# Attention scores and value outputs inside a dense stage: half of the heads with swapped token halves, products cut to 64-row tiles, state products issued one step later

**Trace summary.** The page is one execution under the profiler, slowest core; times in us unless marked ns, Lnnn a source line. Parts: engine busy times, 40 slices in busy tenths (PEclk is TensorE's granted clock), DMA queues, the critical chain, the costliest instruction groups (busy, mean ns, idle before and its releaser), DMA issues.

```text
span 850.7 us, 19729 instructions
## 1 busy us (share of the span) xinstructions
PE 836.2 (98%) x7825; PEld 727.9 (86%) x7825; DVE 509.5 (60%) x1123; ACT 319.0 (37%) x523; POOL 176.1 (21%) x139
## 2 busy tenths in 40 slices
PE   6999999999999999999999999999999999999996
PEld 4777887888777887788777888899999999999996
DVE  7868645444455354534543445359979777887771
ACT  3523231113211131113111322347557766677661
POOL 3323113322333033402320201002111101111010
PEclk9999999999999999999999999999999999999998
DMA  8553301321112113111100104237997668766700
GB/s 314 177 201 114 114 1 59 98 77 38 59 59 77 40 41 114 59 59 39 59 23 2 38 1 180 119 119 255 341 394 258 229 257 335 259 251 255 287 19 19
DMA packets 23858, 115.70 MB, mean 136 GB/s; under 512 B 3340, under 2 KB 9536, under 8 KB 18160
## 3 DMA queue, kind: packets, MB, share of 16 engines
q1 hardware_dynamic: 19696, 100.14, 32.4%
q0 software_dynamic: 3520, 9.87, 3.1%
q10 hardware_dynamic: 576, 4.72, 1.6%
HBM read 101.63 MB, written 14.16 MB: 136 GB/s over the span
## 4 chain that ended last, share of the span: by engine, by line
PE 95%; DVE 3%; DMA 1%; issue 0%; POOLq 0%; SPq 0%; ACT 0%; DVEq 0%
PE bank L1623 35%; PE bank L1670 7%; PE bank L1672 6%; PE bank L1671 6%; PE bank L1745 5%; PE bank L1743 5%; PE bank L1744 5%; PE bank L1704 3%; PE bank L1708 3%; PE bank L1709 3%; PE bank L1710 3%; PE bank L1562 3%; PE bank L1530 2%; PE bank L1488 1%; PE bank L1556 1%; PE bank L1705 1%
## 5 line engine op out<-in xcount | busy, mean ns | idle before, releaser
L1239 DVE TENSOR_TENSOR PP<-SG,bank 128x512 f32<-128x512 f32 (+1 forms) x78 | 49.9, 647 | 205.9 <-issue 125.2
L1623 PE MATMUL bank<-X1H,WH 128*128 128x512 f32 x432 | 168.7, 391 | 0.0
L1623 PE MATMUL bank<-X1L,WH 128*128 128x512 f32 x432 | 168.0, 390 | 0.2 <-DVE X1L L1062 0.2
L1623 PE MATMUL bank<-X1H,WL 128*128 128x512 f32 x432 | 168.0, 390 | 0.0
L788 ACT ACTIVATE SG<-bank 128x512 f32<-128x512 f32 x72 | 43.0, 597 | 238.9 <-PE bank L1623 238.9
L702 ACT ACTIVATE AH<-PP 128x512 fp32r<-128x512 f32 (+1 forms) x78 | 46.1, 598 | 162.0 <-DVE PP L1239 162.0
L1623 PEld LDWEIGHTS bank<-X1H,WH 128*128 128x128 f32 x432 | 81.0, 188 | 17.8 <-issue 1.1
L1623 PEld LDWEIGHTS bank<-X1H,WL 128*128 128x128 f32 x432 | 81.0, 188 | 17.3 <-DVE WL L1056 0.3
L1623 PEld LDWEIGHTS bank<-X1L,WH 128*128 128x128 f32 x432 | 81.1, 188 | 17.1 <-DVE X1L L1062 0.7
L1242 DVE TENSOR_TENSOR AL<-PP,AH 128x512 fp32r<-128x512 f32 (+1 forms) x78 | 62.8, 812 | 50.9 <-ACT AH L702 50.9
L1670 PE MATMUL bank<-AH,WH 128*128 128x512 f32 (+1 forms) x234 | 92.1, 393 | 0.0
(11 more groups left out here) (239 smaller groups left out, 1803.6 us busy)
## 6 DMA issues: line engine op xcount, KB each, us to landing
W_EVEN<-w SPq DMA_DIRECT2D x20, 1536.0 KB, 8.2
W_ODD<-w SPq DMA_DIRECT2D x18, 1536.0 KB, 7.3
RK_IN<-unit_rk SPq DMA_DIRECT2D x19, 736.0 KB, 4.3
V_IN<-unit_v SPq DMA_DIRECT2D x20, 448.0 KB, 3.4
STG<-w_dense ACTq DMA_DIRECT2D x4, 1152.0 KB, 5.5
XG_ODD<-store SPq DMA_DIRECT2D x9, 394.0 KB, 8.2
store<-PAD SPq DMA_DIRECT2D x8, 394.0 KB, 4.7
STG<-w_dense SPq DMA_DIRECT2D x2, 1152.0 KB, 9.1
```

The source lines that it names most:

```text
L1239: return tt(PP[:, part], SG[:, part], VALUE_PS[:, part], ALU.mult)
L1623: last = mm(bank_[:, :], lhs[:, f, m, k * P:k * P + P], rhs[:, k, :], start=(x == 0), stop=(x == len(terms) - 1))
```

**Timings so far.**

| what | value |
|---|---|
| time, median of 3 | 852.28 us (852.01 to 852.72) |
| the profiled execution's own time | 852.52 us |
| its span in the profile | 850.7 us |
| TensorE matmul busy | 836.2 us (98%) |
| VectorE busy | 509.5 us (60%) |
| ScalarE busy | 319.0 us (37%) |
| GpSimd busy | 176.1 us (21%) |
| granted TensorE clock, mean | 0.997 of full speed |
| chain that ended last | TensorE 95%, VectorE 3%, DMA 1% |

**Reference program.**

```python
# r, k, v: (batch 4, heads 8, seq 768, head_dim 48); w, u: (8, 48)
for t in range(S):
    kt, vt, rt = (k[:, :, t], v[:, :, t], r[:, :, t])
    cur = np.einsum('bhd,bhe->bhde', u[None] * kt, vt)
    y[:, :, t] = np.einsum('bhd,bhde->bhe', rt, state + cur)
    state = w[None, :, :, None] * state + np.einsum('bhd,bhe->bhde', kt, vt)
x = y as (3072 tokens, 384)
g = x @ w_gate                     # (384, 1536)
x = (g * sigmoid(g) * (x @ w_val)) @ w_out
logits = x @ moe2_w_gate           # 8 experts
e = argmax(logits)                 # one expert a token
out = softmax(logits)[e] * sigmoid(x @ w_output_gate)[e] * (relu(x @ w1[e]) @ w2[e])
```

**Modification.** The masked half of the scores (later keys by earlier queries) is left out before and after. Now heads 1 and 2 of each four have the two halves of their tokens swapped on the key side (the host rolls the keys used for the state products and the values by 64 tokens, and the power table POWH is made in the swapped order to match). Such a head's earlier keys lie in the lower 64 rows and its later keys in the upper ones. In the scores two neighbouring heads, one swapped and one not, share 192 columns: 64 for the later keys ("short") and 128 for the earlier ones ("long"), one head in the upper and one in the lower rows, with 64 further columns of zeros in AM in front of the short part. The value outputs are cut into a long and a short product per piece, each contracting over 64 rows, with separate output banks for the upper and the lower rows. Four short products of a unit, those with `opens_short`, go over all 128 columns, zeros included, so that every part of the output banks is written. Masking takes one operation a half instead of two, and adding the output two operations instead of four. A unit's state products and state update move from its own odd step to the even step of the next unit, ahead of the key sums there, and they use bank 7 instead of bank 5. GpSimd's scaling of KH (`scale_kt`) moves with them for the first unit of each block.

```diff
@@ -57,14 +57,22 @@
 C_LEN = C_ISH + LATE
 C_ENT = C_LEN + LATE
 C_THR = C_ENT + 2 * NE
-C_ALL = C_THR + TOK // HALF
+C_CAUSAL = C_THR + TOK // HALF
+PART = P + P // 2
+C_ALL = C_CAUSAL + PART
 
 
 STRIP = 32
 STRIPS = (((0, 0), (0, 2), (0, 1)), ((1, 0), (0, 3), (1, 1)), ((1, 2), (2, 0), (1, 3)), ((2, 2), (2, 1), (2, 3)))
 
 
+SWAPPED = slice(1, 3)
+
+
 class Head:
+
+
+
 
 
 
...
@@ -73,9 +81,13 @@
         self.rows = slice(64 * self.x, 64 * self.x + HD)
         self.keys = slice(self.s * P, self.s * P + P)
         self.v = I_V + h * VW
+        self.swapped = self.s in range(PAIRS)[SWAPPED]
+        self.long, self.short = (LATER, EARLIER) if self.swapped else (EARLIER, LATER)
+        self.pair = self.s // 2
 
 
 class Piece:
+
 
 
 
...
@@ -84,10 +96,14 @@
         k, strip = STRIPS[h // 2][h % 2 + i]
         self.out = slice(STRIP * strip, STRIP * strip + STRIP)
         self.cols = slice(k * P, k * P + P)
+        self.later_cols = slice(k * P + P // 2, k * P + P)
+        self.alone = h % 2 + i != 1
+        self.opens_short = self.alone and self.head.x == (1 if self.head.swapped else 0)
 
 
 LOWER = [Piece(h, i) for h, i in ((0, 0), (1, 1), (0, 1), (2, 1), (2, 0), (3, 1), (1, 0), (3, 0))]
 UPPER = [Piece(h, i) for h, i in ((4, 0), (5, 1), (4, 1), (6, 1), (6, 0), (7, 1), (5, 0), (7, 0))]
+HEADS_OF_PAIRS = [[Head(PAIRS * x + 2 * q + s) for x in range(2) for s in range(2)] for q in range(2)]
 BOTH = [p for four in ((LOWER, 0), (UPPER, 0), (LOWER, 4), (UPPER, 4)) for p in four[0][four[1]:four[1] + 4]]
 
 
...
@@ -253,6 +269,10 @@
         return (ExpertTile(EARLY + 2 * i, 2 * EARLY + 3 * i, 2 * EARLY + 3 * i - 1, 2 + 2 * i, 2, 1, i + 1),
                 ExpertTile(EARLY + 2 * i + 1, 2 * EARLY + 3 * i + 2, 2 * EARLY + 3 * i, 4 + i, 1, 0, i + 2, i))
 
+    AM_FIRST = AM[:, :].rearrange("p (x s t) -> p x s t", x=2, s=PAIRS)
+    AM_PARTS = AM[:, :].rearrange("p (x q t) -> p x q t", x=2, q=2)
+    ZEROS, SHORT, LONG = slice(0, P // 2), slice(P // 2, P), slice(P, 2 * P)
+
     class Unit:
 
...
@@ -274,9 +294,9 @@
                 self.rk, self.v = RK_START[b], V_START[b]
                 self.rk_sem, self.v_sem, self.loads = rk_start_loaded[b], v_start_loaded[b], 16
             else:
-                self.kw, self.rxk, self.rw, self.kh, self.am = KW, RXK, RW, KH, AM
+                self.kw, self.rxk, self.rw, self.kh, self.am = KW, RXK, RW, KH, AM_PARTS
                 self.scores = self.y = bank[5], bank[6]
-                self.c_banks, self.u = (bank[7], bank[0]), bank[5][:, PAIRS * VW:2 * PAIRS * VW]
+                self.c_banks, self.u = (bank[7], bank[0]), bank[7][:, PAIRS * VW:2 * PAIRS * VW]
                 self.rk, self.v = RK_IN[self.odd], V_IN[self.odd]
                 self.rk_sem, self.v_sem = rk_loaded[self.odd], v_loaded[self.odd]
                 self.loads = 16 * (2 * c + b // 2) - 16
...
@@ -625,18 +653,21 @@
                 nc.gpsimd.tensor_tensor(u.kh[:, :], u.rk[:, I_KT:I_KT + PAIRS * PR], POWT[:, :],
                                         ALU.mult).then_inc(kt_scaled, 1)
 
-            def scale_unit(u):
+            def scale_without_kt(u):
                 scale_rk(u)
                 scale_k(u)
                 scale_r(u)
-                if not u.last:
-                    scale_kt(u)
 
             def scale_units(n):
-                for u in units_of_block(n)[1:]:
-                    scale_unit(u)
+                units = units_of_block(n)
+                if not units[0].last and not (isinstance(n, int) and n == 0):
+                    scale_kt(units[0])
+                for u in units[1:]:
+                    scale_without_kt(u)
+                    if not u.last:
+                        scale_kt(u)
                 if not (isinstance(n, int) and n == CH - 2):
-                    scale_unit(units_of_block(n + 1)[0])
+                    scale_without_kt(units_of_block(n + 1)[0])
 
             u0, u1, u2, u3 = [Unit(0, b) for b in range(BATCH)]
             pool.wait_ge(k_start_scaled, 3)
...
@@ -1007,31 +1041,26 @@
                     need(dve, y_ready, u.i - 1 if u.i >= 2 else 0)
                 else:
                     dve.wait_ge(y_ready, u.behind)
+                    dve.wait_ge(causal_loaded, 16)
                 for half in range(2):
                     dve.wait_ge(scores_ready, 2 * u.i + half + 1)
-                    made = u.scores[half][:, :].rearrange("p (j t) -> p j t", j=PAIRS)
-                    strict = mask.unsqueeze(1).broadcast_to([P, PAIRS, P])
                     if u.first:
-                        last = tt(u.am[:, half, :, :], made, strict, ALU.mult)
+                        made = u.scores[half][:, :].rearrange("p (j t) -> p j t", j=PAIRS)
+                        last = tt(u.am[:, half, :, :], made, mask.unsqueeze(1).broadcast_to([P, PAIRS, P]), ALU.mult)
                     else:
-                        tt(u.am[EARLIER, half, :, :], made[EARLIER, :, :], strict[EARLIER, :, :], ALU.mult)
-                        last = tt(u.am[LATER, half, :, LATER], made[LATER, :, LATER], strict[LATER, :, LATER], ALU.mult)
+                        made = u.scores[half][:, 0:2 * PART].rearrange("p (q t) -> p q t", q=2)
+                        last = tt(u.am[:, half, :, SHORT.start:LONG.stop], made, causal.unsqueeze(1).broadcast_to([P, 2, PART]), ALU.mult)
                     last.then_inc(masked, 1)
 
             def add_output(u):
                 dve.wait_ge(c_used, u.i + 1)
-                if u.first or u.last:
-                    dve.wait_ge(y_ready, u.i + 1)
-                else:
-                    dve.wait_ge(u_ready, u.i + 1)
-                if u.first:
-                    last = tt(X1[:, :, u.out], u.y[:, 0:DM].rearrange("p (k t) -> p k t", k=KT), X1[:, :, u.out], ALU.add)
-                else:
-                    low, high = u.y
-                    tt(X1[:, 0, u.out], low[:, 0:P], X1[:, 0, u.out], ALU.add)
-                    tt(X1[EARLIER, 1, u.out], low[EARLIER, P:2 * P], X1[EARLIER, 1, u.out], ALU.add)
-                    tt(X1[LATER, 1, u.out], high[LATER, P:2 * P], X1[LATER, 1, u.out], ALU.add)
-                    last = tt(X1[:, 2, u.out], high[:, 2 * P:3 * P], X1[:, 2, u.out], ALU.add)
+                dve.wait_ge(y_ready, u.i + 1)
+                last_of_y = u.y
+                if not u.first:
+                    first_of_y, last_of_y = u.y
+                    tt(X1[:, :, u.out], first_of_y[:, 0:DM].rearrange("p (k t) -> p k t", k=KT), X1[:, :, u.out], ALU.add)                        .then_inc(half_added, 1)
+                    dve.wait_ge(half_added, u.i - BATCH + 1)
+                last = tt(X1[:, :, u.out], last_of_y[:, 0:DM].rearrange("p (k t) -> p k t", k=KT), X1[:, :, u.out], ALU.add)
                 last.then_inc(y_added, 1)
 
             def add_state(u):
...
@@ -1263,13 +1287,18 @@
                             copy_ranks(n)
                     if first and f == 0:
                         dve.wait_ge(u_ready, BATCH)
+                        dve.wait_ge(y_ready, BATCH)
+                        nc.vector.memset(AM_PARTS[:, :, :, ZEROS], 0.0).then_inc(parts_zeroed, 1)
                     if f // 2 < len(units):
                         u = units[f // 2]
                         if f % 2 == 0:
                             own_key(u)
                             mask_scores(u)
+                            if not (first and f == 0):
+                                if not unit_before(u).last:
+                                    add_state(unit_before(u))
                         else:
-                            finish_unit(u)
+                            add_output(u)
                     if first:
                         if f % 2 == 0 and f // 2 + 1 < PIECES:
                             dense_lows(f // 2 + 1)
...
@@ -1517,19 +1546,27 @@
                     if isinstance(u.i, int) and u.i == BATCH:
                         pe.wait_ge(state_ready, 2)
                         pe.wait_ge(kh_copied, BATCH)
-                    else:
-                        pe.wait_ge(state_ready, min(u.i, UNITS - BATCH) if isinstance(u.i, int) else u.i)
                     pe.nop(nofuse=True)
+                    scores_in_parts(u)
+                    return
                 for s in range(PAIRS):
                     for x in range(2):
                         a = Head(PAIRS * x + s)
                         to, w, r = u.scores[x][:, a.keys], u.kw[a.rows, a.keys], u.rw[a.rows, a.keys]
-                        if u.first:
-                            last = mm(to, w, r, start=True, stop=True)
-                        else:
-                            mm(to[EARLIER, :], w[:, EARLIER], r, start=True, stop=True)
-                            last = mm(to[LATER, LATER], w[:, LATER], r[:, LATER], start=True, stop=True)
+                        last = mm(to, w, r, start=True, stop=True)
                         if s == PAIRS - 1:
+                            last.then_inc(scores_ready, 1)
+
+            def scores_in_parts(u):
```

(68 more changed lines are left out.)

**Predicted.** TensorE, busy all through the dense stage, was taken as the bound. Scores 0.21 us plus value outputs 0.08 us gave 0.29 us a unit, 5.8 us over 20 units: 846.5 us, between 843.8 and 850.5.

**After the run.** Change in run time: -0.5%.

| what | before | after |
|---|---|---|
| time, median of 5 runs each | 852.2 us | 848.58 us (848.16 to 848.71) |
| ratio to before | | 0.995, 95% interval 0.9937 to 0.9962 |
| the profiled execution's own time | 852.52 us | 848.71 us |
| span | 850.7 us | 846.9 us |
| VectorE busy | 509.5 us | 476.3 us |

A forecast was written before the change was run, and what follows sets the result against it.

The forecast's parts named there:

- Time saved between dense products counts one for one, and VectorE's work counts for nothing: Dense stage: TensorE never stops, so unit work between dense products counts fully; fewer DVE mask operations and GpSimd's order bring nothing.
- Scores, 0.21 us a unit: Scores of 20 dense units: all four tiles stream 384 columns, where upper ones streamed 512; 0.81 us for 1.02 us.
- Value outputs, 0.08 us a unit after all changeovers: Value outputs: tiles stream 384 or 448 columns for 512, about 0.80 us for 0.90; saved changeover mostly returns behind.
- way to a slower kernel: Value outputs: 64 instructions for 32, at 18 ns each 1.15 us; with no scores gain about 857 us; slower 0.08.
- An in-order queue that makes some tiles wait: Value outputs on TensorE: the in-order queue makes some tiles wait, so the columns saved count only 0.05 to 0.10 us.

**Why the prediction came out right in its direction and range, and high in its gain.**

The forecast was 846.5 us (843.8 to 850.5), 5.8 us less than before, made of 0.21 us a unit from the scores and 0.08 us from the value outputs, over 20 units. The measured time is 848.58 us, 3.6 us less than before (ratio 0.995, 0.9937 to 0.9962). The scores were the gain, as forecast; the value outputs gave almost nothing, and one wait on VectorE that had been hidden took a part of the scores' gain.

**The main cause.** The scores run on four 64-row by 64-column tiles of TensorE at once, and the group lasts as long as the fullest tile. Before, the two tiles of the earlier keys streamed 512 columns each and the others 256; with half of the heads swapped all four stream 384. The group went from 1.03 us to 0.83 us in 15 of 20 units, 0.16 us less on average over all. Over 20 units that is 3.1 us of the 4.05 us by which the dense stage became shorter (535.03 to 530.98 us). With the uneven load alone put back into the changed kernel the scores took 1.07 us, the dense stage 535.61 us and the kernel 854.68 us, 0.2% above the kernel before; all of the gain was gone. The trace agrees with what the Trainium skill says in "TensorEngine Tiling (Array Packing)", Key Properties: different tiles work in parallel. So the scores are priced by their fullest tile and not by the sum of their columns.

**Time saved between dense products counts one for one, and VectorE's work counts for nothing: the first half right, the second not everywhere.** TensorE was busy for 100 us of the stretch from 200 to 300 us before, and 99.98 us after. VectorE's masking fell from 44.3 to 20.2 us and its busy time in all by 33 us, and GpSimd's work was reordered, and neither brought time: the kernel with the uneven scores kept both and lost everything. But VectorE does set the time in the first unit of each of the five blocks. There the dense product behind the scores waits until VectorE has read the key sums out of its bank. Before, 1.03 us of scores hid that wait; after, it shows.

**Scores, 0.21 us a unit: right in the usual unit, too large over all 20.** The usual unit gave 0.20 us. In the first unit of each block the scores' last product starts as early as in the others, but the dense product behind starts only 0.14 us after the end of VectorE's read. These five groups lasted 0.91 (three times), 0.98 and 1.27 us, so 0.8 us of the gain stayed away, and the term is 3.1 us in place of 4.2 us. In the first unit of all, which became 0.24 us longer than before, the new zeroing of AM (0.27 us of VectorE) stands right ahead of that read. The trace shows these waits; no kernel without them was measured.

**Value outputs, 0.08 us a unit after all changeovers: this step failed, and it is the term that was too large.** The forecast counted 384 or 448 columns a tile in place of 512 (0.10 us by 1.64 ns a column, 0.05 to 0.10 us with waits in the queue) and let the changeover saved in front mostly return behind. Measured for a unit with state products, state reads, value outputs and state products together went from 0.60 + 0.90 + 0.56 = 2.06 us to 0.46 + 1.03 + 0.57 = 2.06 us; unrounded, 0.01 us more. Three things make that up:
- The move of the state products alone costs. With only that move done to the old kernel it took 854.02 us, 0.2% slower (1.0011 to 1.0031). The value outputs, then followed by a dense product, lasted 1.01 us in place of 0.90 us. The move gave back 0.11 us in front of four of the five blocks, where the state products now follow routing products on tiles of the same shape (0.68 us to the next group in place of 0.79 to 0.80 us).
- State reads and value outputs are now both on 64-row by 32-column tiles, and the reads give way after 0.46 us, not 0.60 us: 0.14 us saved. The profile shows it as state reads whose shape (48*32) is followed by 64*32 in place of 128*32. The Trainium skill, same page and section, has a rule for that: changing the tiling mode drains TensorE, changing the tile does not. By that rule the 0.14 us in front is a drain that went, the 0.11 us behind (1.01 for 0.90) is one that came, and the 0.11 us at the routing products is one that went; the trace agrees with all three.
- The value outputs themselves became no shorter: 1.03 us to the dense product, against 1.01 us with full-height tiles and 512 columns a strip. The split by itself costs: with all short products widened to 128 columns, so that the fullest tile has 512 columns again but in 64 records instead of 32, the group took 1.09 us. The columns saved then gave 0.06 us (1.09 to 1.03) and not the 0.10 us of the forecast.

The split of the value outputs thus gained 0.12 us a unit against the kernel with the state products moved (1.61 to 1.49 us), all of it by the changeover, and the move took as much where there are state products. Only the last four units, which have none, kept 0.12 us each, about 0.5 us. The sum by groups is 3.1 us from the scores, 0.5 us from the last four units, -0.2 us from the other 16 and 0.4 us from the routing products, 3.8 us. The other 0.3 us of the 4.05 us are at the opening of the dense stage, ahead of the first unit: the profile of the kernel before has a wait of 0.23 us for VectorE there that the one after has not. The kernel with the uneven scores, whose opening has the same instructions, has it again, so that part is scatter and no gain of the change.

**Why the value outputs do not follow their columns: open.** Three simple accounts fell. Not columns of the fullest tile alone: with 64 columns more on the fullest tiles they took 1.09 us, with 64 fewer on all tiles 1.00 us, 0.06 and 0.03 us where 0.10 us was due. Not the number of instructions alone, which the forecast had named as the way to a slower kernel (857 us): with 48 records in place of 64 and the same columns a tile as with 64 fewer, 0.98 us for 1.00 us, and not the 0.79 us of a fixed pace. Not simply long products in a row on one tile: with the second and third round of products exchanged, which leaves fewer of them, they took 1.06 us, longer. So both the columns and the order have a part, and so has the split into twice as many records; what ties them together is not shown.

**An in-order queue that makes some tiles wait, as the forecast had it: not borne out.** The Trainium skill says in "TensorE: Matmul & The Clock Gate", Step-by-step, that matmuls stay in program order and only weight loads are pulled ahead. The records of small tiles differ, and the measurement decides. In the scores before, each head's long product (L1530) is issued ahead of its short one (L1531), and a short one is the last of the group, but the last four records to start are long ones:

```profile
248.65 0.22 PE L1531 MATMUL bank<-RW,KW 48*64 48x64 f32 x1
248.74 0.39 PE L1530 MATMUL bank<-RW,KW 48*64 48x128 f32 x4
```

So a product whose tile is taken does not hold back products for other tiles. In the kernel with the uneven scores, where two long products for the same tile are issued one behind the other, a strict order would by an estimate have taken about 1.5 us (1.64 ns a column, as the forecast drew from the scores and state reads, 0.18 us of changeover, and each pair's second product holding up the rest); the group took 1.07 us. How far ahead a tile may run, and whether that limit is what the value outputs lose their time to, was not tried. Which order would be the shortest was not tried either.

**The way to a slower kernel** (value outputs limited by 64 instructions, 857 us) did not come: 64 weight loads and products passed in 1.03 us with the changeover in it, while the forecast's bad case wanted 1.15 us without it. Part of it did: at the same 512 columns on the fullest tile, 64 records took 0.08 us more than 32.

**What to carry to other kernels.**

Measure a group of small matmuls as the distance from its start to the start of the next group, changeover and all, and even out the load of its tiles where data can be permuted on the host. Look at the tiling of the group in front and the group behind before moving one: a change of tile shape cost 0.11 to 0.14 us here, so moving a group of 0.56 us away from a neighbour of its own shape ate as much as splitting the value outputs had brought. Columns saved on the fullest tile counted almost fully on four tiles with long and short products in whole rounds (0.20 us of 0.21 us), and on eight tiles with mixed lengths only in part (0.06 us of 0.10 us), less than the 0.08 us that the split had cost. And where a group becomes shorter, look for the wait that it had hidden: here the read of a bank by VectorE took 0.8 us of the 4.0 us that the scores would have given.

**What was not expected of the hardware.**

- The state reads' 32 records give way to value outputs on tiles of the same size after 0.46 us and to tiles of full height after 0.60 us, though the reads are unchanged. Routing products on 128-row by 32-column tiles give way to their own shape after 0.68 us and to 64-row tiles after 0.79 to 0.80 us.
- Small products for different tiles do not start in program order: four records of long score products started behind the last record of a short one that is issued after them.
- The same value products took 1.03 or 1.06 us by the order of their rounds. Score products with the same 512 columns on the fullest tile took 1.03 us with long and short ones alternating and 1.07 us in rounds of four, where two heads also wrote the same columns of a bank.
- On eight tiles, 64 columns more on the fullest tiles cost 0.06 us, 64 fewer on all gave 0.03 us and 16 records fewer 0.02 us: no single term governs the group.
